# Attention scores of two heads in one step, each on 64 rows of the array

**Profile.** One profiled execution on the slowest core, in us unless ns is written; L12 is line 12 of the kernel. 1 busy time (PEld: TensorE's weight loads), 2 busy tenths in 40 slices (PEclk: granted clock), 3 DMA queues, 4 the chain that ended last, 5 costly groups with the idle time before them and its releaser, 6 DMA issues.

```text
span 843.4 us, 15166 instructions
## 1 busy us (share of the span) xinstructions
PE 800.3 (95%) x5137; PEld 700.7 (83%) x5138; DVE 445.8 (53%) x934; ACT 257.4 (31%) x621; POOL 259.1 (31%) x191
## 2 busy tenths in 40 slices
PE   6899999999579999999589999999999999999997
PEld 4677787786479899998579899989989999999996
DVE  4578778778856243244565643434443434444332
ACT  5465665565423322133211121121111112112111
POOL 7778778773012151104278910010000001000000
PEclk9899999999879999999979999999999999999999
DMA  7788888874829757068433220010002002001001
GB/s 159 189 203 235 235 213 227 231 206 123 287 78 326 251 158 247 31 215 303 158 91 100 63 75 0 0 42 33 0 0 75 0 0 75 0 0 38 1 1 38
DMA packets 94474, 99.16 MB, mean 118 GB/s; under 512 B 63984, under 2 KB 65136, under 8 KB 93936
## 3 DMA queue, kind: packets, MB, share of 16 engines
q1 hardware_dynamic: 85792, 70.89, 29.5%
q0 software_dynamic: 4208, 14.95, 6.2%
q10 hardware_dynamic: 4448, 13.01, 4.3%
HBM read 64.78 MB, written 20.19 MB: 101 GB/s over the span
## 4 chain that ended last, share of the span: by engine, by line
PE 91%; DVE 4%; DMA 1%; issue 1%; SPq 1%; ACT 0%; POOL 0%; DVEq 0%; POOLq 0%
PE bank L999 24%; PE bank L1010 23%; PE bank L947 11%; PE bank L961 9%; PE bank L817 5%; PE bank L805 5%; PE bank L828 4%; PE bank L852 2%; PE bank L798 2%; PE bank L771 2%; PE bank L834 1%; PE bank L985 1%; PE bank L934 1%; PE bank L807 1%; DMA u_sb<-y_slots,from_i 1%
## 5 line engine op out<-in xcount | busy, mean ns | idle before, releaser
L1534 DVE TENSOR_SCALAR g_sb<-bank,alpha_sb 128x384 f32<-128x384 f32 x96 | 59.3, 618 | 211.6 <-PE bank L999 211.5
L1191 ACT CAST g_hi<-g_sb 128x384 fp32r<-128x384 f32 x96 | 49.4, 515 | 321.0 <-DVE g_sb L1536 321.0
L999 PE MATMUL bank<-u_hi,wi_hi 128*128 128x384 f32 x384 | 130.2, 339 | 1.4 <-DVE u_lo L1507 1.4
L999 PE MATMUL bank<-u_hi,wi_lo 128*128 128x384 f32 x384 | 130.2, 339 | 0.0
L999 PE MATMUL bank<-u_lo,wi_hi 128*128 128x384 f32 x384 | 129.7, 338 | 0.0
L1010 PE MATMUL bank<-wo_lo,g_hi 128*128 128x512 f32 x285 | 112.7, 395 | 0.0
L1010 PE MATMUL bank<-wo_hi,g_lo 128*128 128x512 f32 x285 | 112.4, 394 | 0.0
L1010 PE MATMUL bank<-wo_hi,g_hi 128*128 128x512 f32 x285 | 111.7, 392 | 0.6 <-DVE g_lo L1540 0.6
L1079 ACT ACTIVATE p_sb<-bank,neg_max 128x128 f32<-128x128 f32 (+2 forms) x144 | 79.4, 552 | 66.9 <-DVE neg_max L1231 63.5
L947 PEld LDWEIGHTS bank<-rows_t,w_sb 128*128 128x128 f32 x832 | 97.4, 196 | 2.5 <-DVE rows_t L1449 1.5
L947 PE MATMUL bank<-rows_t,w_sb 128*128 128x128 f32 x832 | 97.6, 280 | 1.1 <-DVE rows_t L1449 1.1
(11 more groups left out here) (176 smaller groups left out, 1208.0 us busy)
## 6 DMA issues: line engine op xcount, KB each, us to landing
w_sb<-in_moe_w_dram ACTq DMA_DIRECT2D x6, 2048.0 KB, 8.0
w_sb<-in_moe_w_dram SPq DMA_DIRECT2D x6, 2048.0 KB, 10.0
qk_t<-qk_t SPq DMA_DIRECT2D x30, 288.0 KB, 3.4
w_sb<-in_moe_w_dram SPq DMA_DIRECT2D x16, 512.0 KB, 4.6
qk_t<-qk_t SPq DMA_DIRECT2D x34, 144.0 KB, 2.5
v_nat<-in_v_dram SPq DMA_DIRECT2D x32, 128.0 KB, 2.5
y_out<-in_moe_w_out_dram POOLq DMA_DIRECT2D x16, 256.0 KB, 2.9
out_dram<-y_out SPq DMA_DIRECT2D x16, 256.0 KB, 2.6
```

The source lines that it names most:

```text
L999: last = pe.matmul(dst, w[:, j, P * f:P * f + P], u[:, j, :], start=z == 0, stop=z == len(terms) - 1)
L1534: dve.tensor_scalar(g, a, 0.0, alpha_sb[:, f:f + 1], ALU.min, ALU.mult).then_inc(neg_done, 1)
```

**Old kernel.**

| what | before |
|---|---|
| time, median of 3 (lowest to highest) | 845.14 us (843.28 to 846.15) |
| span of the profiled execution | 843.4 us |
| TensorE busy | 800.3 us (95%) |
| VectorE busy | 445.8 us (53%) |
| ScalarE busy | 257.4 us (31%) |
| GpSimd busy | 259.1 us (31%) |
| in 140 to 180 us: TensorE, VectorE, ScalarE, GpSimd busy | 40.00, 31.89, 23.67, 30.81 us |
| granted clock of TensorE, 0 to 20, 20 to 40, 140 to 180 us | 1.00, 0.83, 1.00 |

**Reference program.**

```
B, H, S, D = 4, 8, 576, 64
scores = q @ k^T / sqrt(D)              # per head: 576 x 576
scores = where(row // 64 >= column // 64, scores, -1e9)
attn = exp(scores - max); attn = attn / (sum + 1e-9)
attn_out = attn @ v                     # heads side by side: 2304 x 512
x = moe(attn_out); out = moe2(x)
```

**Modification.** Scores of both heads are computed in one step, head 0 on array rows 0 to 63 and head 1 on rows 64 to 127, into two different PSUM banks. Each head's scores are three products over 64 rows (high*high, high*low, low*high) in place of two over 128 rows, and nothing is swapped. The last queries of both heads use a block layout (`both_hi`, `both_lo`) over 128 rows, also in three products. A pair has four steps (tiles 0 and 1, tile 2, tile 3, the last queries); a step's maxima are taken for both heads at once. The transposes use a ring of two banks, `p_t` is double, and the value product is in two parts. `qk_chunk` for pair n+2 is placed inside the steps, with waits for its evacuation by ScalarE. GpSimd's split works on 128 partitions at a time, and fills the block layout for the last queries.

```diff
...
+        TILES_OF = [[0, 1], [2], [3], [FULL]]
+        EXPS_OF = [2 * len(t) for t in TILES_OF[:JOINT]] + [1]
+        EXPS = sum(EXPS_OF)
+        TURNS = 2 * JOINT + 1
+        MAXIMA = STEPS_IN
...
-            def swap_high(n, par, h):
-
-                sp.wait_ge(hi_done, 2 * n - 1 + h)
-                sp.dma_start(columns(other(h), n, LOW_AT[h], S).bitcast(F32), high(n, h)[:, 0:S].bitcast(F32)
-                             ).then_inc(swapped[par][h], 16)
...
+            def both_tails(n, par):
+
+                for h in range(2):
+                    for both, part in ((both_hi, qk_hi), (both_lo, qk_lo)):
+                        pool.tensor_tensor(both[own(h), par, HALF * h:HALF * h + HALF], part[own(h), par, MAIN:S].bitcast(F32),
+                                           zero_c[own(h), :].to_broadcast([HALF, HALF]), ALU.add).then_inc(both_done, 1)
+                pool.wait_ge(both_done, 4 * n + 4)
+
             def split_pair(n, par, second=False):
 
                 pool.wait_ge(qk_evac, QC * n)
                 if not second:
-                    pool.wait_ge(s_done, UNITS * (n - 1))
-                for h in range(2):
-                    src = raw_t[own(h), par]
-                    pool.tensor_tensor(high(par, h), src, zero_c[own(h), :].to_broadcast([HALF, 2 * S]), ALU.add).then_inc(hi_done, 1)
-                    pool.wait_ge(hi_done, 2 * n - 1 + h)
-                    pool.tensor_tensor(low(par, h), src, high(par, h).bitcast(F32), ALU.subtract).then_inc(lo_done, 1)
-
-                    pool.wait_ge(lo_done, 2 * n - 1 + h)
-
+                    pool.wait_ge(s_done, STEPS_IN * (n - 1))
+                src = raw_t[:, par]
+                pool.tensor_tensor(qk_hi[:, par], src, zero_c[:].to_broadcast([P, 2 * S]), ALU.add).then_inc(hi_done, 1)
+                pool.wait_ge(hi_done, n)
+                pool.tensor_tensor(qk_lo[:, par], src, qk_hi[:, par].bitcast(F32), ALU.subtract).then_inc(lo_done, 1)
+                pool.wait_ge(lo_done, n)
+                both_tails(n, par)
+
+            pool.wait_ge(first_lo, 2)
+            both_tails(0, 0)
             split_pair(1, 1, second=True)
 
 
...
+            def scores(s, n, par, first=False):
+
+                if isinstance(n, int) and n == 0:
+                    pe.wait_ge(first_lo, 2)
                 else:
-                    h, i = tile_of(c)
-                    n_keys, a = keys_of(c), bank[BANKS_OF[c][0]]
-                    keys = HIGH_AT[h] + S + TAIL
-                    for at in (HIGH_AT[h], LOW_AT[h]):
-                        pe.matmul(a[:, 0:n_keys], qk_t[:, par, at + TAIL + P * i:at + TAIL + P * i + P],
-                                  qk_t[:, par, keys:keys + n_keys], start=at == HIGH_AT[h], stop=False)
-                    last = pe.matmul(a[:, n_keys - HALF:n_keys], mask_l[:], mask_r[:], start=False, stop=True)
+                    pe.wait_ge(lo_done, n)
+                if first:
+                    if s == 1:
+                        pe.wait_ge(qk_evac, QC)
+                else:
+                    pe.wait_ge(p_done, exps_before(n, s - 1) if s >= 2 else exps_before(n - 1, s + 3))
+                if s == JOINT:
+                    pe.wait_ge(both_done, 4 * n + 4)
+                    for z in range(2):
+                        keys = slice(S + S // 2 * z, S + S // 2 * z + S // 2)
+                        for q, k in ((both_hi, qk_hi), (both_hi, qk_lo), (both_lo, qk_hi)):
+                            last = pe.matmul(score_bank(s, z)[:, 0:S // 2], q[:, par, :], k[:, par, keys],
+                                             start=k is qk_hi and q is both_hi, stop=q is both_lo)
+                else:
+                    for i in TILES_OF[s]:
+                        for q, k in ((qk_hi, qk_hi), (qk_hi, qk_lo), (qk_lo, qk_hi)):
+                            for h in range(2):
+                                pe.matmul(score_bank(s, h)[:, score_at(i):score_at(i) + keys_of(i)],
+                                          q[own(h), par, P * i:P * i + P], k[own(h), par, S:S + keys_of(i)],
+                                          start=i == TILES_OF[s][0] and q is k, stop=False, skip_group_check=True)
+                    for h in range(2):
+                        if s == 0:
+                            to = score_bank(s, h).rearrange("p (t c) -> p t c", c=2 * P)[:, :, HALF:P]
+                            ones = mask_r[own(h), :].rearrange("p (t c) -> p t c", t=2)
+                        else:
+                            to = score_bank(s, h)[:, keys_of(i) - HALF:keys_of(i)]
+                            ones = mask_r[own(h), 0:HALF]
+                        last = pe.matmul(to, mask_l[own(h), :], ones, start=False, stop=True, skip_group_check=True)
                 last.then_inc(s_done, 1)
...
+            def probs_t(s, h, n):
+
+                pe.wait_ge(p_done, exps_before(n, s + 1) if s == JOINT else exps_before(n, s, h + 1))
+                t = RING[(h + (s == 2)) % 2]
+                src = probs(s, h)
+                if s == JOINT:
+                    t, tiles = ring_banks, range(QT)
+                else:
+                    tiles = [score_at(i) // P + j for i in TILES_OF[s] for j in range(i + 1)]
+                for j in tiles:
+                    last = pe.transpose(t[:, P * j:P * j + P], src[:, P * j:P * j + P], ident[:])
                 last.then_inc(pt_tr, 1)
 
...
-                for unit in range(FULL):
+            def probs_v(n, par, units):
+
+
+                if 0 in units:
+                    pe.wait_ge(v_loaded, 48 * n + 48)
+                    pe.wait_ge(pt_evac, TURNS * n + TURNS - 1)
+                    pe.wait_ge(head_part_done, n + 1)
+                for unit in units:
                     for h in range(2):
                         last = pe.matmul(O_MAIN[HALF * h:HALF * h + HALF, P * unit:MAIN], v_nat[:, unit, h, :],
-                                         p_t[:, h, unit, P * unit:MAIN], start=unit == 0, stop=unit == FULL - 1)
-                last.then_inc(pv_done, 1)
-                pe.wait_ge(pt_evac, UNITS * n + UNITS)
+                                         p_t[:, par, h, unit, P * unit:MAIN], start=unit == 0, stop=unit == FULL - 1)
+                if FULL - 1 in units:
+                    last.then_inc(pv_done, 1)
...
-            pe.wait_ge(ident_0, 10)
+
+
+                pe.wait_ge(first_lo, 2) if first else pe.wait_ge(pt_evac, TURNS * n)
+                probs_t(0, 0, n)
+                if turns(n):
+                    qk_chunk(0, n + 2, par, RING[1][:, 3 * P:])
+                probs_t(0, 1, n)
+                scores(2, n, par)
+                if not first:
+                    probs_v(n - 1, 1 - par, [0, 1])
+
+
+                pe.wait_ge(pt_evac, TURNS * n + 2)
+                probs_t(1, 0, n)
+                if turns(n):
+                    pe.wait_ge(qk_evac, QC * n + QC + 1)
+                probs_t(1, 1, n)
+                scores(JOINT, n, par)
+                if not first:
+                    probs_v(n - 1, 1 - par, [2, 3])
+                    probs_v_tail(n - 1)
+                pe.wait_ge(pt_evac, TURNS * n + 3)
+                if turns(n):
+                    qk_chunk(1, n + 2, par, RING[0])
+
+
+                pe.wait_ge(pt_evac, TURNS * n + 4)
+                probs_t(2, 0, n)
+                if turns(n):
+                    pe.wait_ge(qk_evac, QC * n + QC + 2)
+                probs_t(2, 1, n)
+                if not last:
+                    scores(0, n + 1, 1 - par)
+                if turns(n):
+                    pe.wait_ge(pt_evac, TURNS * n + 5)
+                    qk_chunk(2, n + 2, par, RING[1])
+
+
+                pe.wait_ge(pt_evac, TURNS * n + 6)
+                if turns(n):
+                    pe.wait_ge(qk_evac, QC * n + QC + 3)
+                probs_t(JOINT, 0, n)
+                if not last:
+                    scores(1, n + 1, 1 - par)
+                if not first:
+                    to_rows(n - 1)
+
...
+            def exps(s, n, par, first):
+                act.wait_ge(max_done, MAXIMA * n + s + 1)
+                for h in range(1 if s == JOINT else 2):
+
+                    if s >= 2:
+                        act.wait_ge(pt_tr, turns_before(n, s - 2, h + 1))
+                    elif not first:
+                        act.wait_ge(pt_tr, turns_before(n, 0) if s == 1 else turns_before(n - 1, 2, h + 1))
+                    for i in TILES_OF[s]:
+                        at, keys = score_at(i), keys_of(i)
+                        to = probs(s, h)[:, at:at + keys]
+                        if s == JOINT:
+                            to, src = to.rearrange("p (z c) -> p z c", z=2), joint_scores()
+                        else:
+                            src = score_bank(s, h)[:, at:at + keys]
+                        act.activation(to, src, ACT.Exp, bias=neg_max[:, i, h:h + 1],
+                                       accum_out=row_sum[:, par, i, h, 0:1]).then_inc(p_done, 1)
 
             def o_out(n):
```

(186 more changed lines are left out.)

122 lines of the change are left out of this document (43 added, 79 removed).

**Outcome.** Slower: a run takes 1.4% more time than it did.

| | before | after |
|---|---|---|
| time, median of 4 runs (lowest to highest) | 845.06 us (843.28 to 846.15) | 857.57 us (855.40 to 859.01) |
| ratio to before | | 1.0145 (95%: 1.0118 to 1.0172) |
| profiled execution: its time, its span | 843.4 us (span) | 859.01 us, 857.2 us (span) |
| one pair in the steady state | 12.56 us | 13.58 us |
| start of the last value product | 215.54 us | 224.51 us |

What follows compares the result with a forecast made beforehand. TensorE was taken to bound the kernel where the change acts. With 13 pairs bringing nothing, the sum was 845.1 - 4.2 - 0.5 (both at the start) + 0.6 (end) = 841 us, range 832 to 856.

Steps and rivals of the forecast that it cites:

- TensorE bounds the attention: In the attention TensorE is busy without a gap, 12.56 us a pair; VectorE and ScalarE have slack.
- The score products of both heads run side by side: In the eight score tiles, both heads' products overlap, so 3,840 columns remain of 5,120: 0.7 us less a pair.
- The rival of the prediction: 64-row score products do not overlap: 15 pairs cost up to 30 us more; slower by over 0.3% had chance 0.28.
- the 24 weight loads set the pace: Alternative cause of the slower outcome in the score tiles: weight loads limit 64-row products, 4.1 us instead of 2.1.
- Two waits for ScalarE's copies of turned chunks: With two ring banks, transposes stall on ScalarE's copies: 0.4 us in the third step, 0.8 before the last step's.
- The gain of 1.2 us a pair is given back almost whole: Per attention pair, waits cancel the savings: about 12.6 us a pair, so 13 pairs bring nothing.
- its 0.2 us for fewer masks and switches: In each attention pair, fewer mask products and switches save TensorE 0.2 us.
- The start wins 4.7 us: At the kernel's start, 4.2 us saved from the swap's wait and 0.5 from the slower first pair after it.
- The swap's wait of 4.23 us: At the kernel's start, the wait of 4.23 us for the swap goes away.
- At the end 0.6 us were expected as loss: Pair 14's rows product and VectorE's reading of it stand right ahead of the last value product: 0.6 us more.

**Why the prediction was wrong.**

It said 841 us (832 to 856), and the kernel takes 857.6 us, 1.0145 times the time before (1.0118 to 1.0172). The main cause of the loss is that TensorE stands still behind the turned keys: it issues that chunk, and the next thing in its list, the transposes of the last queries, needs the same PSUM bank, which ScalarE has first to copy (0.59 us, plus the hand-overs). That wait is 0.91 us in each pair. With the chunk moved ahead of a score step, and nothing else, a pair fell from 13.58 to 12.66 us and the kernel from a ratio of 1.0145 to 1.0016, which is 10.9 of the 12.5 us.

- **TensorE bounds the attention.** Right: it was busy for 40.00 of 40 us before, and the wait of 0.91 us taken away brought 0.92 us a pair.
- **The score products of both heads run side by side, worth about 1.2 us a pair with masks and joint unit.** Right. 512 columns for both heads take 0.23 us, as long as one product of 512 columns over all 128 rows in a kernel that had the scores so. Scores, masks and joint unit together went from 4.80 to 3.62 us, 1.18 less. The Trainium skill agrees (TensorE: Matmul & The Clock Gate, "The mechanism"): products on different row groups of the array overlap. The rival of the prediction, that they do not and the pair loses up to 2 us by it, is refuted, although its side of the time came true. So is its other half, that the 24 weight loads set the pace: two loads of 64 rows take 0.19 us together, as one over all rows.
- **Two waits for ScalarE's copies of turned chunks, 0.4 us between the transposes of the third step and 0.8 us ahead of those of the last.** Right in place and kind; the trace has 0.44 and 0.91 us, together 0.15 more.
- **"The gain of 1.2 us a pair is given back almost whole, and I expect a pair at about 12.6 us."** This is the step that failed: 13.58 us. The sum set the gain against the waits alone and took the rest of TensorE's list as unchanged; of switches it had only a gain, in its 0.2 us for fewer masks and switches. That rest (transposes, value product, rows product) grew from 7.76 to 8.62 us, which with the 0.15 us of longer waits is the missed 1.0 us. Of the growth, 0.52 us lies in the transposes. With each score product streamed over all 128 rows in place of two side by side on 64, and half the products left out, a pair took 0.72 us less; 0.53 of it lies at three places where transposes are followed by a product on 64 rows, 0.17 to 0.18 us each. The Trainium skill has the rule that fits (TensorEngine Tiling (Array Packing), "Key Properties"): changing the tiling mode drains TensorE. The trace agrees, with 0.70 us from the five transposes to the first score product in place of 0.52, and with a weight load of 64 rows that starts only 0.17 us after the loads of the transposes are over. The other growth, 0.15 us in the value product (now in two parts) and 0.19 us in the rows product, is there with the scores on all rows too (2.35 and 1.32 us against 2.21 and 1.15), and no run shows its cause.
- **What it adds up to.** Over 13 pairs the missed 1.0 us makes 13.1 us where nothing was expected. Put into the sum of the prediction it gives 854 us, still inside the range; the late stores below, with 2.5 us, carry it past 856. The start and the end were each missed by 1.8 us, in opposite directions, so that they cancel by luck.
- **The start wins 4.7 us.** Too much: pair 1 begins 2.9 us earlier only (25.47 against 28.37 us). The swap's wait of 4.23 us is gone, but the slow stretch behind it has moved and not gone: the granted clock is 1.00 in place of 0.83 in 20 to 40 us, and 0.91 in place of 1.00 in 0 to 20, where it is 0.66 from 15 to 20 us, behind an idle time of 1.41 us. The first pair also has waits for ScalarE's copies of its own (0.25 and 0.72 us idle). At the end 0.6 us were expected as loss; from pair 14 on to the last value product the kernel wins 1.2 us (22.5 against 23.7 us), as those pairs turn no chunks and so have neither of the two waits. In sum -2.9 + 13.1 - 1.2 = 9.0 us, the 8.97 us by which the last value product is late.
- **Not in the prediction: the stores.** The value product of the pair before ends late in a pair, not at its start. SyncE waits for it before it loads the last values, and seven stores of attention rows stand behind that in SyncE's list. They began at 223.18 us in place of 210.81, 3.4 us more than the attention was late, and the gather for the first expert waited. From the last value product to the first expert product it was 25.75 us in place of 23.23. With the stores issued ahead of those loads it was 23.41 us; with the chunk moved as well, the ratio fell from 1.0016 to 0.9986.

With both the third chunk moved and the stores early, the kernel is at 0.9986 of the time before (0.9972 to 1.0000): the change as an idea is worth about nothing to 0.3%, and its order of work cost 1.4%. Shown are the chunk's wait (10.9 us), the stores (2.3 us in the trace; by time 2.5 us with the chunk moved as well, while alone, 854.95 against 857.57 us, the intervals overlap) and the cost of the 64-row form (0.72 us a pair). The second wait, 0.44 us, was not removed by the one reordering tried: with the second chunk early, VectorE's copy of a ring bank took its place and a pair stayed at 12.67 us. A third ring bank was not tried.

**What to carry to other kernels.**

Where an engine saturates a stage, every bank that another engine has to clear needs work between the filling and the next use, at least as long as the copy with its hand-overs; look for each pair of neighbours in the list that share a bank, and put the longest independent step between them. When a sum sets a gain against known waits, add a term for the seams: each entry from full-array work into 64-row products cost 0.17 us here, and three of them a pair ate 0.5 of the 0.9 us that the form saved on its products and masks. When a block of work moves within a step, look also at what queues wait for its end, the store and load lists above all.

**What was not expected of the hardware.**

Two fp32r products on 64 rows each overlap in full: 2 x 512 columns in 0.23 us, 2 x 384 in 0.17 us (159.56 to 159.73), while 2 x 128 and 2 x 256 both take 0.11 to 0.12 us, so from 256 down to 128 columns nothing is saved. And the MLP stage, with the same code, took 414.2 to 417.8 us from run to run, so that a difference of 3 us in the span of one profile says nothing of a change ahead of it; the starts of stages do.
